# Seven half-size products for the up projection of the second feed-forward

## The edit

The second feed-forward takes its tiles in pairs. For a pair, the activations are a 2 x 2 grid of blocks (tile by half of the 512 inputs) and the up weights another (half of the inputs by half of the 1024 outputs). The four output blocks come from seven block products of a Strassen-like scheme (the Winograd form) instead of eight; each of the seven is 6 matmuls of 128x512. GpSimd forms four sums of activation blocks, VectorE four sums of weight blocks once, and both go through the same split in high and low parts as before. Three PSUM banks (X, Y, W) gather the products; VectorE adds them with five additions of 128x512 per pair and ScalarE copies two, into an SBUF tensor `h2`, from which maximum, exponential and product are then read. Two sets of statistics columns replace one. The hardware loops of the second feed-forward become unrolled code. All seven products of pair 0 are placed in the last block of the first feed-forward, and the orders on all engines around the first and last pair are new: on VectorE, for instance, the first sums of pair 1 stand between the moments and the normalisation of tile 0.

```diff
-        W3, W4 = 0, NF1 // 2
+        B11, T3, B21, B22, T1, T2, T4 = range(0, 14, 2)
+        W4 = NF1
...
+        P1, P6, P2, P5, P7, P4, P3 = range(1, 8)
+        U2, U3, H22, H21, H12 = range(1, 6)
+        SPLITS = [B11, B21, B22, T1, T3, T2, T4]
+        LOWS = [B11, T3, B22, T1, B21, T2, T4]
...
+            def sum_x2(u):
+                z = 4 * u
+                pool.wait_ge(x2_in, 16 * (u + 1))
+                nc.gpsimd.tensor_tensor(x2_raw[:, S3, :], x2_raw[:, A11, :], x2_raw[:, S1, :], ALU.subtract)\
+                    .then_inc(x2_summed, 1)
+                pool.wait_ge(x2_summed, z + 1)
+                nc.gpsimd.tensor_tensor(x2_raw[:, S1, :], x2_raw[:, S1, :], x2_raw[:, A22, :], ALU.add).then_inc(x2_summed, 1)
+                pool.wait_ge(x2_summed, z + 2)
+                nc.gpsimd.tensor_tensor(x2_raw[:, S2, :], x2_raw[:, S1, :], x2_raw[:, A11, :], ALU.subtract)\
+                    .then_inc(x2_summed, 1)
+                pool.wait_ge(x2_summed, z + 3)
+                nc.gpsimd.tensor_tensor(x2_raw[:, S4, :], x2_raw[:, A12, :], x2_raw[:, S2, :], ALU.subtract)\
+                    .then_inc(x2_summed, 1)
+            def split_x2_lo(u):
+                pool.wait_ge(x2h_done, u + 1)
+                nc.gpsimd.tensor_tensor(x2_lo[u % 2], x2_raw, x2_hi[u % 2].bitcast(f32), ALU.subtract).then_inc(x2l_done, 1)
...
+            def up_product(u, bank, a, b, first):
+                for k in range(2):
+                    one = slice(k * P, (k + 1) * P)
+                    x_h, x_l = x2_hi[u % 2][:, a, one], x2_lo[u % 2][:, a, one]
+                    hi, lo = w_hi[:, b + k, :], w_lo[:, b + k, :]
+                    nc.tensor.matmul(bank, x_h, hi, start=(first and k == 0), stop=False, skip_group_check=True)
+                    nc.tensor.matmul(bank, x_h, lo, start=False, stop=False, skip_group_check=True)
+                    done = nc.tensor.matmul(bank, x_l, hi, start=False, stop=(k == 1), skip_group_check=True)
+                done.then_inc(product, 1)
+            def opening_products(u):
+                pe.wait_ge(x2l_done, u + 1)
+                if u > 0:
+                    pe.wait_ge(h2_copied, u)
+                up_product(u, X, A11, B11, True)
+                if u > 0:
+                    pe.wait_ge(h2_summed, sums(u - 1, H21))
+                up_product(u, Y, S2, T2, True)
+            def middle_products(u):
+                pe.wait_ge(p1_copied, u + 1)
+                up_product(u, X, A12, B21, False)
+                if u > 0:
+                    pe.wait_ge(h2_summed, sums(u - 1, H12))
+                up_product(u, W, S1, T1, True)
+                pe.wait_ge(h2_summed, sums(u, U2))
+                up_product(u, Y, S3, T3, False)
+            def last_products(u):
+                pe.wait_ge(h2_summed, sums(u, U3))
+                up_product(u, Y, A22, T4, False)
+                pe.wait_ge(h2_summed, sums(u, H22))
+                up_product(u, W, S4, B22, False)
...
+                    elif f == NF1 - 3:
+                        pe.wait_ge(w3_lo, 6)
+                        pe.wait_ge(g_done, NB * NF1 - 1)
+                        opening_products(0)
+                        middle_products(0)
                     elif f == NF1 - 2:
...
+                        pe.wait_ge(w3_lo, 7)
+                        last_products(0)
...
+            for p in range(NPAIR - 1):
+                t = 2 * p
+                if p != 1:
+                    opening_products(p + 1)
+                middle_products(p + 1)
+                if p == 0:
+                    pe.wait_ge(gln_in, 32)
+                    pe.wait_ge(x2_act, 2 * NB)
+                    pe.wait_ge(x2_dve, 2 * NB)
+                norm_transposes(t)
+                last_products(p + 1)
+                if p == 0:
+                    solu_down(t, 0)
+                    solu_down(t, 1)
+                    norm_transposes(t + 1)
+                    opening_products(p + 2)
+                else:
+                    norm_transposes(t + 1)
+                    solu_down(t, 0)
+                    solu_down(t, 1)
+                solu_down(t + 1, 0)
+                if p < NPAIR - 2:
+                    solu_down(t + 1, 1)
+            norm_transposes(NT - 2)
+            solu_down(NT - 3, 1)
+            solu_down(NT - 2, 0)
+            norm_transposes(NT - 1)
+            solu_down(NT - 2, 1)
+            solu_down(NT - 1, 0)
+            solu_down(NT - 1, 1)
...
+            def add(out_, u, i, kept, bank, needs):
+                dve.wait_ge(product, products(u, needs))
+                nc.vector.tensor_tensor(out_, kept, bank, ALU.add).then_inc(h2_summed, 1)
+            def first_sums(u):
+                dve.wait_ge(p1_copied, u + 1)
+                add(u2[:, :], u, U2, p1[:, :], Y, P6)
+                add(u3[:, :], u, U3, p1[:, :], Y, P7)
+                dve.wait_ge(h2_summed, sums(u, U3))
+                add(h2[:, 1, 512:1024], u, H22, u3[:, :], W, P5)
...
+                if n == NB * NF1 - 1:
+                    first_sums(0)
...
+            def sum_w3(out_, a, b, op, nth):
+                if nth != 2:
+                    dve.wait_ge(h_done, (NB - 1) * NF1 + out_ + 2)
+                if nth > 1:
+                    dve.wait_ge(w3_summed, nth - 1)
+                nc.vector.tensor_tensor(w_raw[:, out_:out_ + 2, :], w_raw[:, a:a + 2, :], w_raw[:, b:b + 2, :], op)\
+                    .then_inc(w3_summed, 1)
...
+                        if f in (8, 10, 12, 14):
+                            w4_split_lo((f - 8) // 2)
+                        if f == 9:
+                            for k in range(KD):
+                                dve.wait_ge(w3_in[k], 16)
+                            sum_w3(T1, T3, B11, ALU.subtract, 1)
+                            sum_w3(T3, B22, T3, ALU.subtract, 2)
+                        if f == 10:
+                            w3_split_lo(B11)
+                        if f == 11:
+                            sum_w3(T2, B22, T1, ALU.subtract, 3)
+                            w3_split_lo(T3)
+                        if f == 12:
+                            w3_split_lo(B22)
+                            w3_split_lo(T1)
+                        if f == 13:
+                            sum_w3(T4, B21, T2, ALU.subtract, 4)
+                            w3_split_lo(B21)
+                            w3_split_lo(T2)
+                        if f == 14:
+                            w3_split_lo(T4)
...
+            def last_sums(u):
+                add(h2[:, 1, 0:512], u, H21, p1[:, :], Y, P4)
+                add(h2[:, 0, 512:1024], u, H12, u2[:, :], W, P3)
...
+            def solu_max(t):
+                u, done = t // 2, soft[t % 2]
+                if t % 2 == 0:
+                    dve.wait_ge(h2_copied, u + 1)
+                dve.wait_ge(h2_summed, sums(u, H12))
+                nc.vector.reduce_max(column(t, 0), h2[:, t % 2, :], AX.X).then_inc(done, 1)
+                dve.wait_ge(done, SOFT * u + 1)
+                nc.vector.tensor_scalar(column(t, 1), column(t, 0), -1.0, None, ALU.mult).then_inc(done, 1)
+            def solu_product(t):
+                par = t % 2
+                dve.wait_ge(exp_done[par], t // 2 + 1)
+                nc.vector.tensor_tensor(e3[:, par, :], e3[:, par, :], h2[:, par, :], ALU.mult).then_inc(soft[par], 1)
+            def solu_moments(t):
+                u, par, done = t // 2, t % 2, soft[t % 2]
+                z = SOFT * u
+                esum, esum_eps, r, r2, v = (column(t, n) for n in (2, 3, 4, 5, 7))
+                nc.vector.tensor_scalar(esum_eps, esum, EPS_SM, None, ALU.add).then_inc(done, 1)
+                dve.wait_ge(done, z + 4)
+                nc.vector.reciprocal(r, esum_eps).then_inc(done, 1)
                 for q in range(2):
...
+                    nc.vector.bn_stats(bn[par][:, 6 * q:6 * q + 6], e3[:, par, 512 * q:512 * q + 512]).then_inc(done, 1)
+                dve.wait_ge(done, z + 7)
+                nc.vector.tensor_tensor(r2, r, r, ALU.mult).then_inc(done, 1)
+                nc.vector.bn_aggr(mv[par][:, :], bn[par][:, :]).then_inc(done, 1)
+                dve.wait_ge(done, z + 9)
+                nc.vector.tensor_scalar(v, mv[par][:, 1:2], r2, EPS_LN, ALU.mult, ALU.add).then_inc(done, 1)
+            def solu_normalise(t):
+                u, par, done = t // 2, t % 2, soft[t % 2]
+                z = SOFT * u
+                r, rs, a, nb = (column(t, n) for n in (4, 8, 9, 10))
+                dve.wait_ge(rstd_done[par], u + 1)
+                nc.vector.tensor_tensor(a, rs, r, ALU.mult).then_inc(done, 1)
+                dve.wait_ge(done, z + 11)
+                nc.vector.tensor_scalar(nb, mv[par][:, 0:1], a, -1.0, ALU.mult, ALU.mult).then_inc(done, 1)
+                dve.wait_ge(done, z + 12)
+                nc.vector.tensor_scalar(e3[:, par, :], e3[:, par, :], a, nb, ALU.mult, ALU.add).then_inc(done, 1)
+            last_sums(0)
+            solu_max(0)
+            solu_max(1)
```

(258 more changed lines are left out.)

208 lines of the change are left out of this document (46 added, 162 removed).

## What the kernel has to compute

```python
def reference(...):
    y = linear attention with decay per head      # (4, 8, 768, 64), y -> x: 3072 tokens x 512
    # first feed-forward, d_ff 2048
    h = x @ moe_w_in
    g = np.where(h > 0, h, np.exp(np.minimum(h, 0)) - 1)
    x = g @ moe_w_out
    # second feed-forward, d_ff 1024
    h = x @ moe2_w_in                             # 3072 x 512 @ 512 x 1024
    e = np.exp(h - h.max(-1, keepdims=True))
    sm = e / (e.sum(-1, keepdims=True) + 1e-9)
    solu = h * sm
    ln = (solu - solu.mean(-1)) / np.sqrt(solu.var(-1) + 1e-6) * g_ln
    return ln @ moe2_w_out                        # 3072 x 1024 @ 1024 x 512
```

## The kernel as it stood

| What | us |
|---|---|
| time before, median of three | 904.02 (903.86 to 904.19) |
| the profiled execution's own time | 904.89 |
| its span in the trace | 903.1 |
| TensorE matmul busy | 894.6 (99%) |
| VectorE busy | 408.0 (45%) |
| ScalarE busy | 304.1 (34%) |
| GpSimd busy | 117.3 (13%) |

### Its profile

How to read it: one execution, slowest core, us unless ns; L and a number is a source line. 1 busy time by engine, 2 the same in 40 slices (tenths; PEclk the granted TensorE clock), 3 DMA queues, 4 the chain that set the end, 5 groups by cost and what they waited for, 6 DMA issues and landing times.

```text
span 903.1 us, 12782 instructions
## 1 busy us (share of the span) xinstructions
PE 894.6 (99%) x5070; PEld 732.0 (81%) x5070; DVE 408.0 (45%) x712; ACT 304.1 (34%) x509; POOL 117.3 (13%) x106
## 2 busy tenths in 40 slices
PE   8999999999999999999999999999999999999998
PEld 6788888888888888888888888887888888888887
DVE  4765533332323333333423332266765655566563
ACT  2645332322423233332423333353232223322322
POOL 4211101110201111110200000122211111111110
PEclk9999999999999999999999999999999999999999
DMA  9901131110410131110400020312111111111100
GB/s 349 406 18 40 47 94 47 48 48 1 140 32 16 47 94 47 47 47 1 140 1 1 1 70 1 120 63 75 43 38 35 46 46 46 46 46 46 46 35 36
DMA packets 33675, 57.65 MB, mean 64 GB/s; under 512 B 3040, under 2 KB 15584, under 8 KB 33632
## 3 DMA queue, kind: packets, MB, share of 16 engines
q1 hardware_dynamic: 33056, 56.70, 18.2%
q10 hardware_dynamic: 576, 0.33, 0.1%
HBM read 44.44 MB, written 12.58 MB: 63 GB/s over the span
## 4 chain that ended last, share of the span: by engine, by line
PE 96%; DVE 1%; issue 1%; POOL 0%; DMA 0%; ACT 0%; DVEq 0%; POOLq 0%; ACTq 0%
PE ps L462 11%; PE ps L466 10%; PE ps L463 10%; PE ps L440 10%; PE ps L441 10%; PE ps L446 10%; PE ps L535 5%; PE ps L537 5%; PE ps L536 5%; PE ps L477 4%; PE ps L479 4%; PE ps L478 4%; PE ps L394 3%; PE ps L425 3%; PE ps L523 2%
## 5 line engine op out<-in xcount | busy, mean ns | idle before, releaser
L462 PE MATMUL ps<-g_hi,w_hi 128*128 128x512 f32 x384 | 154.0, 401 | 0.0
L651 DVE TENSOR_TENSOR g_lo<-e,g_hi 128x512 fp32r<-128x512 f32 x96 | 74.9, 780 | 170.3 <-ACT g_hi L803 170.1
L440 PE MATMUL ps<-x_hi,w_hi 128*128 128x512 f32 x384 | 149.5, 389 | 0.7 <-ACT x_hi L776 0.7
L466 PE MATMUL ps<-g_lo,w_hi 128*128 128x512 f32 x384 | 149.9, 390 | 0.0
L463 PE MATMUL ps<-g_hi,w_lo 128*128 128x512 f32 x384 | 149.6, 390 | 0.0
L441 PE MATMUL ps<-x_hi,w_lo 128*128 128x512 f32 x384 | 149.4, 389 | 0.0
L646 DVE SCALAR_TENSOR_TENSOR e<-e,ps 128x512 f32<-128x512 f32 x96 | 65.7, 684 | 141.0 <-ACT e L797 141.0
L803 ACT ACTIVATE g_hi<-e 128x512 fp32r<-128x512 f32 x96 | 60.7, 632 | 198.4 <-PE ps L466 187.1
L795 ACT ACTIVATE e<-ps 128x512 f32<-128x512 f32 x96 | 57.3, 597 | 149.6 <-PE ps L446 148.8
L446 PE MATMUL ps<-x_lo,w_hi 128*128 128x512 f32 x384 | 102.6, 389 | 0.0
L462 PEld LDWEIGHTS ps<-g_hi,w_hi 128*128 128x128 f32 x384 | 72.0, 188 | 17.9 <-issue 0.7
(11 more groups left out here) (82 smaller groups left out, 1067.8 us busy)
## 6 DMA issues: line engine op xcount, KB each, us to landing
tiles<-units_dram SPq DMA_DIRECT2D x46, 512.0 KB, 4.7
w_raw<-w_dram SPq DMA_DIRECT2D x32, 256.0 KB, 9.5
x_between<-x SPq DMA_DIRECT2D x24, 256.0 KB, 2.7
x_tile<-x_between SPq DMA_DIRECT2D x24, 256.0 KB, 2.7
out_dram<-y_sb SPq DMA_DIRECT2D x24, 256.0 KB, 2.0
w_raw<-w_in_dram SPq DMA_DIRECT2D x4, 512.0 KB, 5.0
w_raw<-w_out_dram SPq DMA_DIRECT2D x4, 512.0 KB, 3.4
tile<-units_dram SPq DMA_DIRECT2D x2, 512.0 KB, 10.1
```

The source lines that it names most:

```text
L440: nc.tensor.matmul(bank, hi, x_hi[:, j % 2, k, :], start=(k == 0), stop=False)
L462: nc.tensor.matmul(ps[:, 4 + m, :], hi, g_hi[:, f % 2, :], start=(f == 0), stop=False)
L466: last = nc.tensor.matmul(ps[:, 4 + m, :], hi, g_lo[:, f % 2, :], start=False, stop=(f == NF1 - 1))
L651: nc.vector.tensor_tensor(g_lo[:, f % 2, :], e[:, f % 2, :], g_hi[:, f % 2, :].bitcast(f32), ALU.subtract)\
```

## Expected

TensorE was taken to bound the second feed-forward; 904.0 - 16.5 (matmuls) + 0.8 + 4.6 + 1.7 + 1.1 + 1.5 (waits and weight preparation) gave about 897 us, 8 times in 10 between 891.5 and 902.

## Measured

The kernel needs nearly the same time, 0.37% less.

| What | before | after |
|---|---|---|
| time, median of nine executions each, us | 904.09 | 901.03 (900.4 to 901.9) |
| ratio, with its 95% interval | | 0.9963 (0.9954 to 0.9972) |
| the profiled execution's own time / its span, us | 904.89 / 903.1 | 900.97 / 899.2 |
| TensorE matmuls, count and busy us | 5070, 894.6 | 4998, 882.3 |
| VectorE / GpSimd busy us | 408.0 / 117.3 | 454.7 / 171.2 |

A forecast was written before the change was run, and what follows sets the result against it.

The forecast's parts named there:

- Matmuls removed: Second feed-forward: twelve pairs drop 72 matmuls at 0.229 us, all on TensorE's path, 16.5 us less.
- The steady pairs stay dense: Steady pairs: 72 matmuls (16.5 us) cover VectorE's chain of about 15.6 us; some 0.1 us a pair lost, 22.2 us needed.
- The start: Third pair: only 48 matmuls (11.0 us) lie ahead of VectorE's chain, so TensorE waits about 4.6 us.
- The dearer weight preparation in the last block: Last block of the first feed-forward: preparing the weights costs more, 1.5 us added.
- Tile 1's addition: Before the third pair: TensorE waits about 0.8 us for an addition queued behind tile 1's product on VectorE.
- The end: Last pair: tile 22's chain exceeds the 36 matmuls ahead of it by about 1.7 us.
- The wait of 1.1 us at the first transposes of the kernel before: Second feed-forward before the change: TensorE's only wait in this part, 1.1 us, once.
- The way to a slower kernel: Second feed-forward: longer reductions, additions or chain waits make VectorE's cycle some 24 us a pair, about 908 us; slower 0.07.

## Afterwards

### Why the prediction gave the right direction and more than twice the gain

The forecast was a gain of 7.0 us, and 3.1 us were measured. Pairs count from 0, so pair 2 is the third. The main cause of the small gain: GpSimd's subtraction of 128x1792 (3.95 us), which starts 0.07 us before a one-column multiply of VectorE in the normalisation of tile 3, holds that multiply for 3.90 us, in which TensorE stands still before pair 2's fifth product. With GpSimd's subtraction alone started after that normalisation the kernel took 897.1 us instead of 901.0 us.

- **Matmuls removed: right.** The forecast took 72 matmuls at 0.229 us, 16.5 us. The trace has 4998 matmuls instead of 5070, spaced 0.227 us: 16.3 us.
- **The steady pairs stay dense: right.** 22.2 us a pair were forecast and about 0.1 us of waiting; 22.41 us were measured. VectorE's first addition ends 1.3 us before the product that needs it (706.36 and 707.62), where its chain, summed from rows, left 0.9 us.
- **The start: the step that failed.** The forecast gave 4.6 us of waiting to the third pair (pair 2), since only 48 matmuls cover VectorE's chain there. The mechanism was right and was confirmed: with GpSimd's subtraction delayed the wait was 4.12 us. But the term was sized by VectorE's row durations alone: it left out that GpSimd could hold VectorE, and in the changed kernel the wait was 7.87 us. The clock was not in the sum at all. The term of 4.6 us was 9.7 us in fact: 4.1 us for the position of pair 2's additions, which stand behind the whole chain of tiles 2 and 3 on VectorE, 3.8 us for the hold and 1.8 us for six matmuls and eight transposes at half clock.
- **What the hold is.** The forecast asked of GpSimd only whether it would be done in time, not what it would keep others from. In the changed kernel its subtraction grew from 128x512 (1.29 us) to 128x1792 (3.95 us), so a hold can be three times as long. The kernel before already had one: its multiply of one column took 1.24 us once (start 634.83), beside a subtraction of 1.29 us, where 0.159 us is the median. TensorE did not wait for it, and it was in none of the rows that the forecast used. The Trainium skill, page "SBUF — State Buffer", section "Who interferes with whom", says that VectorE and GpSimd share a port pair, that a VectorE instruction with two SBUF inputs contends with a GpSimd instruction that reads SBUF, and that the one issued first keeps it for its whole length. The traces agree that two such instructions contend: the multiply has two SBUF inputs and took 3.90 us beside 3.95 us, 1.24 us beside 1.29 us and 0.68 us beside 0.73 us, while in the steady pairs an addition with one input in PSUM (start 709.18) took its usual 0.69 us inside a subtraction that ran from 706.00 to 710.03. On who comes first they agree in these three, where GpSimd's record starts 0.06 or 0.07 us earlier. With the additions of pair 2 moved up on VectorE and the subtraction delayed in one pair only, a normalisation was held for 4.64 us though its own record starts 0.09 us before GpSimd's (674.09 and 674.18), so the recorded starts do not settle which of two such near instructions goes first.
- **Why only once.** In the changed kernel the long subtraction meets the multiply in one pair only. In the steady pairs it waits for ScalarE's high part and starts about 1 us after the start of VectorE's normalisation (706.00, behind 704.96), when that is over. Before pair 2's fifth product ScalarE had its high part ready at 652.4, early, so the subtraction followed directly on GpSimd's reciprocal square root, which is just what VectorE's multiply waits for too: the two are released together.
- **The clock.** While TensorE stood still from 652.9 to 660.8 its granted clock went from 1.00 to 0.50, and it was back at 1.00 only at about 665. With 34 matmuls of no use in the idle stretch the clock stayed at 1.00 and the kernel took 898.9 us, though the wait for VectorE had not become shorter. The Trainium skill, page "TensorE: Matmul & The Clock Gate", Part 1, says that the array's clock is 1.2 GHz when idle and that activity releases the 2.4 GHz; the trace agrees, with matmuls spaced 0.43 us and 0.227 us. An idle stretch of 4.12 us, with the hold removed, also ended at half clock; the 1.1 us wait in the last pair did not.
- **Small terms.** The dearer weight preparation in the last block was forecast at 1.5 us; it cost nothing that the trace shows. Tile 1's addition was forecast at 0.8 us and cost 0.5 us. The end was forecast at 1.7 us; 1.5 us are seen there, 1.1 us of them one wait. The wait of 1.1 us at the first transposes of the kernel before, which the forecast left standing, is gone.
- **The way to a slower kernel** that the forecast named as the strongest was a VectorE cycle of some 24 us a pair and 908 us. It did not happen; what came instead was one event outside the steady state.

The position of the additions, the hold and the half clock behind them together account for the 9.7 us. With the additions of pair 2 moved up and the subtraction started behind the normalisation in every pair, TensorE had no wait over 0.5 us between the first pair's transposes and the last pair, and the kernel took 891.3 us, 9.7 us less than the changed kernel. With the additions moved up and the subtraction delayed for one pair only, the hold came back at the next pair in the profiled execution (a normalisation of 4.64 us, where 0.81 us is the usual) and the median was 896.6 us; one execution of its four took 891.7 us.

### What to carry to other kernels

When work on GpSimd becomes longer, ask not only when it is done but which VectorE instruction starts while it runs: a one-column instruction in a chain can cost nearly the whole length of a long GpSimd instruction (3.90 of 3.95 us here), above all where one result of GpSimd releases both. Such a hold is no wait in the trace: the held instruction is shown as busy. Look for an instruction whose longest duration is far from its median, in the kernel before too (1.24 us against 0.159 us here). A wait that places the long instruction behind the chain cost nothing here, and it must be given to every repetition, since a faster start shifts the next one into the same trap. Price a forecast wait of TensorE of some microseconds with the half clock behind it, and where a loop's steady state has a margin of about 1 us, look at the first and last rounds one by one.

### What was not expected of the hardware

- The held instruction is recorded as running. The multiply shows as 3.90 us busy, with only the usual 0.67 us of idle time before it, and with the additions of pair 2 moved up and the subtraction delayed in one pair only the normalisation's record starts 0.09 us ahead of GpSimd's and still lasts 4.64 us. So a hold is found by a duration far from the median of its group, not in the waits.
- Holds of other lengths stand in the traces too: 1.24 us in the kernel before, beside a subtraction of 1.29 us, and in the changed kernel a one-column multiply beside a GpSimd sum of 128x256. VectorE, then GpSimd of the changed kernel:

```profile
637.16 0.68 DVE L845 TENSOR_TENSOR stats<-stats 128x1 f32<-128x1 f32 x1
```

```profile
637.10 0.73 POOL L375 TENSOR_TENSOR x_raw<-x_raw 128x256 f32<-128x256 f32 x1
```

- One kernel can fall on either side of a hold from one execution to the next: with the additions moved up and the subtraction delayed in one pair only it took 896.2 to 897.8 us three times and 891.7 us once. That the hold was absent in the one is not shown by a trace; it is inferred from its time, which is within 0.5 us of that of the kernel whose subtraction is delayed in every pair.
